# Stage 1 of an attention and two-layer kernel: blocks of 128 tokens, another order of loads, and another sharing of the weight splitting

### What does this kernel compute?

```python
# x: (1, 12480, 128), inducing: (32, 128), w_in: (128, 2048), w_out: (2048, 128)
def mab(q, kv):
    s = scale * (q @ kv.transpose(0, 2, 1))
    s = s - s.max(-1, keepdims=True)
    a = np.exp(s)
    a /= a.sum(-1, keepdims=True) + 1e-09
    return a @ kv

h = mab(I, x)                      # stage 1: 32 inducing rows attend to all tokens
x = mab(x, h)                      # stage 2: every token attends to h
h1 = x @ moe_w_in
y = np.maximum(0.01 * h1, h1) @ moe_w_out
h2 = y @ moe2_w_in
return (h2 * (1.0 / (1.0 + np.exp(-1.702 * h2)))) @ moe2_w_out
```

### What was edited?

Blocks of stage 1 become 128 tokens high and groups 512 tokens wide: six groups of four blocks and a last one of 48 tokens in one block. x of groups 2 and 4 is loaded ahead of w_out1 and w_in2. The rounded parts of pieces 2 and 3 of w_out1, of all pieces of w_in2 and of pieces 0 and 1 of w_out2 are made by ScalarE, between its copies of groups 2, 3 and 4; GpSimd keeps both steps of two pieces and the subtraction of eight. VectorE makes both steps of pieces 2 and 3 of w_out2, among its copies of groups 4 and 5 (LAST is 6). The diff leaves out the buffer shapes, the semaphores' declarations and the remaining slices by `high(g)`.

```diff
@@ -34,10 +34,11 @@
 
 
 
-    GROUPS1 = [(b, min(b + 4, BLOCKS)) for b in range(0, BLOCKS, 4)]
+
+    TURN, WIDE = 128, 512
+    GROUPS1 = [(b, min(b + WIDE, QTOK)) for b in range(0, QTOK, WIDE)]
     GROUPS = len(GROUPS1)
     LAST = GROUPS - 1
-    WIDE = GROUPS1[0][1] * BLOCK
     WINDOW = 512
 
 
@@ -60,6 +61,9 @@
 
     WARM_UP = 14
     ALL_CONSTS = 3 + QUARTERS
+
+
+    ROUND_AT = {3: (0, 1), 4: (2, 3, 4, 5)}
 
     BY_ACT = 3
 
@@ -191,17 +196,25 @@
...
+        def n_blocks(g):
+            return -(-n_tokens(g) // TURN)
+
+        def high(g):
+
+            return min(TURN, n_tokens(g))
...
+        def second_piece(k):
+
+            return ((w_in2_sb, w_in2_hi, w_in2_lo), (w_out2_sb, w_out2_hi, w_out2_lo))[k // PIECES] + (k % PIECES,)
...
@@ -264,11 +277,11 @@
             for q in (0, 2):
                 sp.dma_start(x_t_q[:, q, tokens(0)], x_t_dram[:, q, tokens(0)]).then_inc(x_quarter_loaded[q], 16)
             load_x(1)
+            load_x(2)
             sp.dma_start(w_out1_sb[:, :], w_out1).then_inc(w_out1_loaded, 16)
-            load_x(2)
             load_x(3)
+            load_x(4)
             sp.dma_start(w_in2_sb[:, :], w_in2).then_inc(w_in2_loaded, 16)
-            load_x(4)
             load_x(5)
             sp.dma_start(w_out2_sb[:, :], w_out2).then_inc(w_out2_loaded, 16)
             load_x(6)
@@ -321,19 +334,20 @@
             pool.wait_ge(consts_ready, ALL_CONSTS)
 
             pool.wait_ge(w_out1_loaded, 16)
-            for j in range(PIECES):
+            for j in range(2):
                 nc.gpsimd.tensor_copy(piece(w_out1_hi, j), piece(w_out1_sb, j)).then_inc(w1_hi_ready, 1)
                 pool.wait_ge(w1_hi_ready, j + 1)
                 nc.gpsimd.tensor_tensor(piece(w_out1_lo, j), piece(w_out1_sb, j), piece(w_out1_hi, j).bitcast(fp32),
                                         ALU.subtract).then_inc(w1_ready, 1)
-            for w, hi, lo, loaded, before in ((w_in2_sb, w_in2_hi, w_in2_lo, w_in2_loaded, 0),
-                                              (w_out2_sb, w_out2_hi, w_out2_lo, w_out2_loaded, PIECES)):
-                pool.wait_ge(loaded, 16)
-                for j in range(PIECES):
-                    nc.gpsimd.tensor_copy(piece(hi, j), piece(w, j)).then_inc(w2_hi_ready, 1)
-                    pool.wait_ge(w2_hi_ready, before + j + 1)
-                    nc.gpsimd.tensor_tensor(piece(lo, j), piece(w, j), piece(hi, j).bitcast(fp32),
-                                            ALU.subtract).then_inc(w2_ready, 1)
+            for j in range(2, PIECES):
+                pool.wait_ge(w_hi_by_act, j - 1)
+                nc.gpsimd.tensor_tensor(piece(w_out1_lo, j), piece(w_out1_sb, j), piece(w_out1_hi, j).bitcast(fp32),
+                                        ALU.subtract).then_inc(w1_ready, 1)
+            for k in range(6):
+                w, hi, lo, j = second_piece(k)
+                pool.wait_ge(w_hi_by_act, 2 + k + 1)
+                nc.gpsimd.tensor_tensor(piece(lo, j), piece(w, j), piece(hi, j).bitcast(fp32),
+                                        ALU.subtract).then_inc(w2_ready, 1)
 
         @block.tensor
         def _(pe):
@@ -347,9 +361,9 @@
                     before = k - len(X_BANK)
                     pe.wait_ge((x_even_copied, x_odd_copied)[before % 2], before // 2 + 1)
                 for j in range(n_blocks(g)):
-                    t = (GROUPS1[g][0] + j) * BLOCK
-                    last = nc.tensor.transpose(ps[0:BLOCK, X_BANK[k % len(X_BANK)], j * C:(j + 1) * C],
-                                               x_t_q[:, q, t:t + BLOCK], ident[:, :])
+                    t = GROUPS1[g][0] + j * TURN
+                    last = nc.tensor.transpose(ps[0:high(g), X_BANK[k % len(X_BANK)], j * C:(j + 1) * C],
+                                               x_t_q[:, q, t:t + high(g)], ident[:, :])
                 last.then_inc(x_turned, 1)
 
             def s1(g):
@@ -380,8 +394,8 @@
                 for j in range(n_blocks(g)):
                     for q in range(QUARTERS):
                         last = nc.tensor.matmul(ps[q * M:(q + 1) * M, HP_BANK[g], (g % 4) * C:(g % 4 + 1) * C],
-                                                probs[:, g % 2, j * 128 + q * M:j * 128 + (q + 1) * M],
-                                                x_tok[:, g % 2, q, j, :], start=(j == 0), stop=(j == n_blocks(g) - 1))
+                                                probs[0:high(g), g % 2, j * 128 + q * M:j * 128 + (q + 1) * M],
+                                                x_tok[0:high(g), g % 2, q, j, :], start=(j == 0), stop=(j == n_blocks(g) - 1))
                 last.then_inc(hp_ready, 1)
 
             pe.wait_ge(consts_ready, 1)
@@ -504,7 +518,10 @@
                     if exists(t):
                         out, n = ps[:, OUT_BANK[t % 2], 0:width(t)], width(t)
                         if t == 0 and f % 4 == 0:
-                            pe.wait_ge(w2_ready, PIECES + f // 4 + 1)
+                            if f < 8:
+                                pe.wait_ge(w2_ready, PIECES + f // 4 + 1)
+                            else:
+                                pe.wait_ge(w2_late, f // 4 - 1)
                         if t >= 2 and f == 0:
                             pe.wait_ge(out_copied, t - 1)
                         for g in range(STACKS):
@@ -576,6 +593,15 @@
                 copy_x_odd(g)
                 if g == LAST - 1:
                     exp1(LAST)
+                elif g == 2:
+                    act.wait_ge(w_out1_loaded, 16)
+                    for j in (2, 3):
+                        nc.scalar.copy(piece(w_out1_hi, j), piece(w_out1_sb, j)).then_inc(w_hi_by_act, 1)
+                elif g >= 3:
+                    for k in ROUND_AT[g]:
+                        w, hi, _, j = second_piece(k)
+                        act.wait_ge((w_in2_loaded, w_out2_loaded)[k // PIECES], 16)
+                        nc.scalar.copy(piece(hi, j), piece(w, j)).then_inc(w_hi_by_act, 1)
                 copy_p1(g)
             act.wait_ge(top_steps, 4)
             nc.scalar.activation(weights[:, :], peaks[:, :], ACT.Exp, bias=top[:, 1:2], scale=SCALE).then_inc(weights_ready, 1)
@@ -636,7 +662,8 @@
                         n = t * TILES + f
                         act.wait_ge(h2_ready, n + 1)
                         if n == 0:
-                            act.wait_ge(w2_ready, 2 * PIECES)
+                            act.wait_ge(w2_ready, 6)
+                            act.wait_ge(w2_late, 2)
                         h2, w = ps[:, H2_BANK[n % 2], 0:width(t)], width(t)
                         nc.scalar.activation(gelu[:, f % DEPTH, 0:w], h2, ACT.Gelu_apprx_sigmoid)
                         nc.scalar.activation(gelu_hi[:, f % DEPTH, 0:w], h2, ACT.Gelu_apprx_sigmoid).then_inc(gelu_ready, 1)
@@ -654,14 +681,22 @@
                 if g >= 2:
                     dve.wait_ge(hp_ready, g - 1)
                 k = g * QUARTERS + q
-                nc.vector.tensor_copy(x_tok[:, g % 2, q, 0:n_blocks(g), :].rearrange("p b c -> p (b c)"),
-                                      ps[0:BLOCK, X_BANK[k % len(X_BANK)], 0:n_blocks(g) * C]).then_inc(x_even_copied, 1)
+                nc.vector.tensor_copy(x_tok[0:high(g), g % 2, q, 0:n_blocks(g), :].rearrange("p b c -> p (b c)"),
+                                      ps[0:high(g), X_BANK[k % len(X_BANK)], 0:n_blocks(g) * C]).then_inc(x_even_copied, 1)
 
             def peak(g):
                 dve.wait_ge(s1_ready, g + 1)
                 nc.vector.reduce_max(peaks[:, g:g + 1], ps[:, S1_BANK[g % 2], 0:n_tokens(g)], AX.X).then_inc(peak_ready, 1)
                 dve.wait_ge(peak_ready, g + 1)
                 nc.vector.tensor_scalar(peak_bias[:, g:g + 1], peaks[:, g:g + 1], -SCALE, None, ALU.mult).then_inc(peak_bias_ready, 1)
+
+            def split_late(n):
+                w, hi, lo, j = second_piece(6 + n)
+                dve.wait_ge(w_out2_loaded, 16)
+                nc.vector.tensor_copy(piece(hi, j), piece(w, j)).then_inc(w2_late_hi, 1)
+                dve.wait_ge(w2_late_hi, n + 1)
+                nc.vector.tensor_tensor(piece(lo, j), piece(w, j), piece(hi, j).bitcast(fp32),
+                                        ALU.subtract).then_inc(w2_late, 1)
 
             for q in (0, 2):
                 copy_x_even(0, q)
@@ -670,6 +705,8 @@
                 peak(g)
                 for q in (0, 2):
                     copy_x_even(g, q)
+                    if (g, q) in ((LAST - 2, 2), (LAST - 1, 0)):
+                        split_late(g - LAST + 2)
             peak(LAST)
             nc.vector.reduce_max(peak_col[:, :], peaks[:, :], AX.X).then_inc(top_steps, 1)
             dve.wait_ge(top_steps, 1)
```

More of the change, by code:

```diff
@@ L95, in attention_moe_kernel @@
         early = ExitStack()
-        x_tok = sb("x_tok", [BLOCK, 2, QUARTERS, 4, C], fp32, early)
-        probs = sb("probs", [BLOCK, 2, 4 * 128], fp32, early)
+        x_tok = sb("x_tok", [TURN, 2, QUARTERS, 4, C], fp32, early)
```

(23 more changed lines are left out.)

### What did one profiled run look like?

How to read it: one execution, slowest core, us unless ns; L and a number is a source line. 1 busy time by engine, 2 the same in 40 slices (tenths; PEclk the granted TensorE clock), 3 DMA queues, 4 the chain that set the end, 5 groups by cost and what they waited for, 6 DMA issues and landing times.

```text
span 948.7 us, 12405 instructions
## 1 busy us (share of the span) xinstructions
PE 940.1 (99%) x4500; PEld 766.9 (81%) x4500; DVE 742.6 (78%) x1357; ACT 677.6 (71%) x1312; POOL 24.8 (3%) x43
## 2 busy tenths in 40 slices
PE   8999999999999999999999999999999999999998
PEld 6668887888887888887888887888887888888887
DVE  3678777987878887777887777898778797777774
ACT  4697777777776877776867776877766876767676
POOL 5400000000000000000000000000000000000000
PEclk9999999999999999999999999999999999999999
DMA  9200000000001001000000010000000000100000
GB/s 361 88 1 12 19 6 23 13 11 23 14 10 24 1 22 23 1 23 20 4 22 18 6 23 16 8 22 14 10 23 11 12 21 2 23 21 3 16 11 16
DMA packets 48059, 23.65 MB, mean 25 GB/s; under 512 B 32640, under 2 KB 47488, under 8 KB 47488
## 3 DMA queue, kind: packets, MB, share of 16 engines
q1 hardware_dynamic: 47568, 22.38, 8.4%
q10 hardware_dynamic: 432, 0.51, 0.2%
HBM read 10.60 MB, written 6.39 MB: 18 GB/s over the span
## 4 chain that ended last, share of the span: by engine, by line
PE 95%; ACT 2%; DVE 1%; DMA 1%; issue 0%; SPq 0%; DVEq 0%
PE ps L514 10%; PE ps L534 9%; PE ps L517 9%; PE ps L515 9%; PE ps L538 9%; PE ps L535 9%; PE ps L475 9%; PE ps L473 9%; PE ps L472 9%; PE ps L492 9%; DMA x_t<-x_transposed 1%; PE ps L351 1%; ACT leaky L621 1%; ACT relu_hi L620 1%; PE ps L436 1%; PE ps L361 0%
## 5 line engine op out<-in xcount | busy, mean ns | idle before, releaser
L641 ACT ACTIVATE gelu<-ps 128x512 f32<-128x512 f32 (+1 forms) x400 | 236.0, 590 | 242.9 <-PE ps L538 241.3
L822 DVE TENSOR_TENSOR gelu_lo<-gelu,gelu_hi 128x512 fp32r<-128x512 f32 (+1 forms) x400 | 270.7, 677 | 153.6 <-ACT gelu_hi L642 153.5
L811 DVE TENSOR_TENSOR relu_lo<-leaky,relu_hi 128x512 fp32r<-128x512 f32 (+1 forms) x400 | 271.5, 679 | 18.9 <-ACT leaky L621 5.8
L642 ACT ACTIVATE gelu_hi<-ps 128x512 fp32r<-128x512 f32 (+1 forms) x400 | 234.2, 585 | 0.0
L623 ACT ACTIVATE leaky<-ps 128x512 f32<-128x512 f32 (+1 forms) x379 | 226.6, 598 | 0.0
L809 DVE CAST relu_hi<-leaky 128x512 fp32r<-128x512 f32 (+1 forms) x379 | 155.3, 410 | 9.4 <-ACT leaky L623 9.4
L475 PE MATMUL ps<-relu_lo,w_out_hi 128*128 128x512 f32 (+1 forms) x400 | 155.1, 388 | 1.5 <-DVE relu_lo L811 1.5
L514 PE MATMUL ps<-gelu_hi,w_out_lo 128*128 128x512 f32 (+1 forms) x400 | 154.9, 387 | 0.0
L534 PE MATMUL ps<-y_hi,w_in_lo 128*128 128x512 f32 (+1 forms) x400 | 154.4, 386 | 0.5 <-ACT gelu_hi L642 0.5
L517 PE MATMUL ps<-gelu_lo,w_out_hi 128*128 128x512 f32 (+1 forms) x400 | 154.0, 385 | 0.0
L492 PE MATMUL ps<-a_stack,g_stack 128*128 128x512 f32 (+1 forms) x400 | 153.9, 385 | 0.0
(11 more groups left out here) (112 smaller groups left out, 587.5 us busy)
## 6 DMA issues: line engine op xcount, KB each, us to landing
x_t<-x_transposed SPq DMA_DIRECT2D x5, 960.0 KB, 12.1
a_stack<-hi_t SPq DMA_DIRECT2D x176, 16.0 KB, 1.8
a_stack<-lo_t SPq DMA_DIRECT2D x176, 16.0 KB, 1.8
w_out_sb<-w_out SPq DMA_DIRECT2D x2, 1024.0 KB, 13.3
w_in_sb<-w_in SPq DMA_DIRECT2D x2, 1024.0 KB, 15.0
out_chunks<-out_sb SPq DMA_DIRECT2D x3, 240.0 KB, 2.7
out_chunks<-out_sb SPq DMA_DIRECT2D x3, 224.0 KB, 2.7
out_chunks<-out_sb SPq DMA_DIRECT2D x3, 208.0 KB, 2.7
```

Of the source, the lines that this page charges most:

```text
L811: nc.vector.tensor_tensor(relu_lo[:, p % DEPTH, 0:w], leaky[:, p % DEPTH, 0:w], relu_hi[:, p % DEPTH, 0:w].bitcast(fp32), ALU.subtract).th ...
L822: nc.vector.tensor_tensor(gelu_lo[:, f % DEPTH, 0:w], gelu[:, f % DEPTH, 0:w], gelu_hi[:, f % DEPTH, 0:w].bitcast(fp32), ALU.subtract).the ...
```

### How long did it take before?

| | before |
|---|---|
| median of 3 runs | 951.27 us |
| profiled execution, own time | 950.82 us |
| its span | 948.7 us |
| TensorE busy | 940.1 us (99%) |
| VectorE busy | 742.6 us (78%) |
| ScalarE busy | 677.6 us (71%) |
| GpSimd busy | 24.8 us (3%) |
| chain that ended last | TensorE 95%, ScalarE 2%, VectorE 1%, DMA 1% |
| granted TensorE clock | 0.999 |

### What was expected?

TensorE at its own rate bounds most of the span, so only stage 1, the first 37 us, could move: 0.3 - 0.2 + 0.3 + 0.5 + 0.5 - 0.8 = 0.6 us saved of 951.27; predicted 950.5 us, range 948.9 to 951.7.

### Did it help?

New time over old: 1.0037, so close to no change.

The kernel became slower: 954.67 us (median of 18 executions, 953.57 to 960.09) against 951.33 us before (18 executions, 950.80 to 952.62). The ratio is 1.0037, with a 95% interval of 1.0031 to 1.0043, so 3.5 us are lost. The profiled execution took 955.0 us, with a span of 953.0 us (948.7 before).

The account below looks back on a forecast made before the run.

Parts of the forecast that it names:

- the splits at 0.8 us lost: Stage 1, VectorE's splits of w_out2: the second, ahead of the last peak with 0.45 us idle, loses 0.8 us.
- its worst case: Both VectorE splits meet GpSimd and a late w_out2: 3.5 us lost instead of 0.8, time 953.4 us.
- 0.3 us saved by the early x of group 2: TensorE's 0.63 us wait before group 2's scores goes; larger groups 0 and 1 return half: 0.3 us saved.
- 0.2 us lost by wider scores, none by higher blocks: Scores of 512 columns cost 0.05 us more in four groups, 0.2 us; 128-token blocks turn at the 120-token price.
- 1.3 us saved at the end: Stage 1's end: shorter last group saves 0.3 us, fewer products and shorter copies 0.5, fold scaling without GpSimd 0.5.
- ScalarE's roundings fit into its idle time: Stage 1, ScalarE: its eight roundings fit roughly into its idle time, with no cost in the sum.

### Why was the prediction wrong?

The prediction was 950.5 us, in a range of 948.9 to 951.7, and most likely no change (its own sum, 0.6 us saved of 951.27, gives 950.7 us); measured were 954.67 us, a ratio to before of 1.0037 (1.0031 to 1.0043).

**The main cause.** The change lets VectorE split two pieces of the weight w_out2, each by a cast and a subtraction. These splits stand in its list among the copies of x that TensorE needs. VectorE came to the first one at 25.95 us and waited 2.36 us for the load of w_out2. It then ran beside GpSimd, which stretched cast and subtraction from 0.42 and 0.69 us to 1.49 and 1.63 us. TensorE stood 3.37 us, and its clock fell to 0.5 behind that. With these two pieces given back to GpSimd, and everything else of the change kept, the kernel took 952.34 us, a ratio of 1.0010 (1.0001 to 1.0019): 2.6 of the 3.5 us lost are this part's by the ratios, 2.3 us by the medians.

**The step that failed** is the one that put the splits at 0.8 us lost. It had two mechanisms in view, the meeting with GpSimd and a late w_out2, but only in its worst case (3.5 us lost in the splits, 953.4 us in all), and gave 0.04 to any time slower by over 0.2%. Its sum priced the second split, ahead of the last peak, as the one that hurts, and gave the first no cost. In the kernel after, the first one alone stopped TensorE for 3.37 us, with 1.0 us for the clock behind it; the second ran undisturbed (0.42 and 0.69 us). Three things show in its place.

- *The wait for the load.* With the splits reading a weight that had landed by 23.0 us, the first one began at 25.73 us, TensorE's stop of 3.37 us was gone, and the time was 952.81 us. The first split then met less of GpSimd's work too (0.81 and 0.69 us).
- *The meeting with GpSimd.* With GpSimd held back until the splits were done, the first took 0.43 and 0.69 us and TensorE stood 1.69 us, half of the 3.37. The kernel as a whole took 956.99 us, as the subtractions that were put off met VectorE at the end of stage 1 and the clock fell there. The Trainium skill, page "SBUF — State Buffer", section "Who interferes with whom", says that a VectorE cast in a two-port mode contends with GpSimd, and that the one that issues first gets the shared ports for the whole instruction. It also says that a VectorE instruction with two SBUF inputs contends with a GpSimd instruction that reads SBUF. The trace agrees: the cast that began at 28.31 us ended at 29.80 us, 0.28 us after two of GpSimd's subtractions (from 27.01 us, 2.51 us together) had ended, and the subtraction took 1.63 us beside the next two.
- *The clock*, of which the prediction said nothing. With 26 extra turns on TensorE during the same stop the granted clock stayed at 1.00 and the kernel took 953.74 us, ratio 1.0019 (1.0010 to 1.0028). The Trainium skill, page "TensorE: Matmul & The Clock Gate", section "Why this matters for your kernels", advises against idle gaps between bursts of matmuls since the clock falls to half; the stretches of the changed kernel agree, with 1.00 up to 32 us and 0.50 from 33 to 35 us.

The profile before could have warned. These are rows of its timeline, and below them the line with the shortest, middle and longest time from issue to landing of the loads of w_out1 and w_out2:

```profile
8.73 6.55 SPq L273 DMA_DIRECT2D w_out_sb<-w_out  x1
...
24.88 0.69 DVE L657 COPY x_tok<-ps 120x512 f32<-120x512 f32 x1 [0.18 <-PE ps L351]
```

```profile
DMA to landing us min/median/max: 8.4/13.3/18.2
```

The longest, 18.2 us, is that of w_out2, issued at 8.73 us: it landed at 26.9 us. (The shortest is that of w_out1, issued at 2.4 us, which GpSimd began to split at 10.93 us.) VectorE ends the copy ahead of the place of the first split at 25.57 us, so a wait of 1.4 us could be read there, and with wider groups ahead of the load a longer one was to be feared.

**The balance of the profiled pair**, to the copy of h, 36.63 us before and 40.71 us after: 0.44 us late when the exponentials of group 4 are turned (27.15 and 27.59 us), 3.37 us for TensorE's stop, 1.0 us for the clock, and 0.7 us won at the end, which is the remainder; the sum is 4.1 us. From the spreading of the peaks to the copy of h it is 4.95 us before (31.68 to 36.63) and 4.32 us after (36.39 to 40.71), so most of that gain lies there.

**The other terms.**

- *0.3 us saved by the early x of group 2:* not settled. TensorE's wait of 0.63 us before the scores of group 2 is gone. Yet in the profiled pair these scores start 0.27 us later (13.35 and 13.62 us), since x of group 1 landed later: TensorE waited for it 1.43 us, and 0.43 us before. Over all traces the old order gave 13.35 and 14.01 us, the new one with 512-token groups 13.03 to 13.62 us in five, and with 480-token groups 13.02 us. The means, 13.68 us of two and 13.35 us of five, differ by 0.3 us, half of the scatter, so the size of the gain is not shown.
- *0.2 us lost by wider scores, none by higher blocks:* right. Sixteen turns took 2.04 us before and after. From the scores of group 2 to the turns of group 4 it is 13.80 us before and 13.97 us after.
- *1.3 us saved at the end (shorter last group, fewer products, no meeting at the scaling of fold):* right in kind, too large in size, about 0.7 us by the balance above. The scaling took 0.29 instead of 0.83 us, the scores of the last group 0.39 us at the lower clock instead of 0.61 us (0.29 us in the kernels whose clock stayed at 1.00 there) and the last peak 0.20 instead of 0.41 us.
- *ScalarE's roundings fit into its idle time:* in the main. ScalarE waited 0.92 us for w_in2 and 0.86 us for w_out2 in its list. With the order of loads and the roundings alone, blocks of 120 tokens and no split on VectorE, the kernel took 951.45 us, ratio 0.9997 (0.9987 to 1.0007).

Open is how the cost of VectorE's split depends on the rest: put alone into the kernel before it cost 1.2 us (952.88 us, ratio 1.0013, 1.0003 to 1.0022), inside the change 2.6 us. The traces show the load 1.0 us later (28.31 against 27.30 us) and a stop of 3.37 us against 0.49 and 1.15 us, with the clock falling only behind the long one. Open is also the 0.9 us (ratio 1.0010) that is left with the pieces given back to GpSimd. With blocks of 120 tokens as well it is gone (ratio 0.9997), but the two intervals overlap, so a cost of the blocks of 128 tokens, 1.2 us by the two ratios, is not shown.

### What carries over to other kernels?

A piece of work that is off the critical path is cheap only on an engine whose next instructions nobody waits for: before it is put into an engine's list, find when its input lands by a row of the trace (for w_out2 the time from issue to landing showed it), or, where none shows it, take the landing as late, and add the instruction that stands behind it to the chain. The price of a VectorE cast or subtraction read from a stretch where GpSimd is quiet does not hold beside GpSimd; and work that is moved away from one meeting has to be followed to the next one, as holding GpSimd back showed. A stop of TensorE can cost more than its length, as the one of 3.37 us did by 1.0 us, so a sum over waits needs a term for the clock.

### What did the runs show of the hardware?

Executions of the same kernel differ by up to 5 us, and the slower ones have the lower mean granted clock: with GpSimd held back, 952.78 us at a mean clock of 1.000 and 956.71 to 957.81 us at 0.994 or 0.995. TensorE need not stand for the whole of a stretch: in the profiled execution of that kernel it was busy 0.70 of 2 us, and in the next two stretches of 2 us the clock was 0.66 and 0.50. Small VectorE instructions beside GpSimd lose as much time as large ones: a product of 128x7 took 1.18 us instead of 0.17, and the spread of the peaks, 128x4, took 1.17 us instead of 0.23. GpSimd is held up in turn: its subtractions beside VectorE's split took 1.44 and 1.71 us, and 1.28 us where VectorE was elsewhere.
